# Two-expert-layer kernel: the fifth first-layer product as 64-row matmuls on two halves of the array

### What is the reference?

```python
# first layer of experts: one expert for a token
for e in range(8):
    mask = expert_idx == e
    h = np.maximum(x[mask] @ w1[e], 0.0)        # 192 -> 1024
    out[mask] = gate_w[mask, None] * (h @ w2[e])  # 1024 -> 192
# second layer: noisy logits, two experts for a token
for e in range(8):
    for k in range(2):
        mask = top2[:, k] == e
        out[mask] += top2_w[mask, k, None] * (np.maximum(x[mask] @ w1[e], 0.0) @ w2[e])
```

### What was edited?

The fifth matmul of a block, the low part of the weights by the stacked tokens, becomes a 64-row matmul by the high part of the tokens alone. Blocks of an even pair (0 and 2) take rows 0 to 63 of the array, blocks of an odd pair (1 and 3) rows 64 to 127, in alternation, each into its own bank. All eight stand together, between the second and the third pair. So pairs 0 and 1 are finished by them, while pairs 2 and 3 are opened by them. For this `x_h` becomes larger, and ScalarE writes two more 64x128 copies per slot: the high part in the half that does not hold it yet. The fourth matmul reads its 256 columns as two pieces of 128. The wait for the first weights of all four pairs now comes before the eight.

```diff
-        x_h = sb("x_h", [P, 2 * SLOT], f32r)
+        x_h = sb("x_h", [P, SLOT + 2 * SUBS * P], f32r)
+        low_tokens = [slice(SLOT + a * SUBS * P, SLOT + a * SUBS * P + P) for a in range(SUBS)]
+        low_swapped = slice(SLOT + P, SLOT + 2 * P)
+        x_stacked = x_h[:, SLOT:SLOT + 2 * SUBS * P].rearrange("p (a k t) -> p a k t", a=SUBS, k=2)[:, :, 0, :]
...
                     for a in range(SUBS):
-                        own = slice(a * DL, (a + 1) * DL)
-                        last = nc.scalar.activation(x_h[own, SLOT + a * P:SLOT + (a + 1) * P], bank[0][own, SLOT:SLOT + P], ACT.Copy)
+                        own, other = slice(a * DL, (a + 1) * DL), slice((1 - a) * DL, (2 - a) * DL)
+                        nc.scalar.activation(x_h[own, low_tokens[a]], bank[0][own, SLOT:SLOT + P], ACT.Copy)
+                        last = nc.scalar.activation(x_h[other, low_swapped], bank[0][own, SLOT:SLOT + P], ACT.Copy)
                     last.then_inc(xh_ready[m], 1)
...
-                        cols = slice(SLOT + a * P, SLOT + (a + 1) * P)
+                        cols = low_tokens[a]
                         last = V.tensor_tensor(x_h[other, cols], bank[0][own, SLOT:SLOT + P], x_h[own, cols], ALU.subtract)
...
-                        main, stacked = x_h[:, 0:SLOT], x_h[:, SLOT:2 * SLOT]
-                        T.matmul(dst, w1mh[:, f], main, start=True, stop=False)
+                        main = x_h[:, 0:SLOT]
+                        opens = i == 0 and p < PAIRS // 2
+                        T.matmul(dst, w1mh[:, f], main, start=opens, stop=False)
                         T.matmul(dst, w1mh[:, f], x_l[:], start=False, stop=False)
                         T.matmul(dst, w1ml[:, f], main, start=False, stop=False)
-                        T.matmul(dst, w1lh[:, f], stacked, start=False, stop=False)
-                        last = T.matmul(dst, w1ll[:, f], stacked, start=False, stop=True)
-                    last.then_inc(l1_done[m], 1)
+                        last = T.matmul(dst.rearrange("p (a t) -> p a t", a=SUBS), w1lh[:, f], x_stacked, start=False,
+                                        stop=(i == 1 and p >= PAIRS // 2))
+                    if p >= PAIRS // 2:
+                        last.then_inc(l1_done[m], 1)
+
+                def layer1_low(s, e):
+
+                    pe.wait_ge(w1_ready, PAIRS * (PART0[m] + e) + PAIRS)
+                    for first in range(0, PAIRS, 2):
+                        for i in range(2):
+                            for k in range(2):
+                                p, half = first + k, slice(k * DL, (k + 1) * DL)
+                                f = slice((2 * p + i) * P, (2 * p + i + 1) * P)
+                                last = T.matmul(bank[1 + p][:, i * SLOT:(i + 1) * SLOT], w1ll[half, f],
+                                                x_h[half, SLOT + k * P:SLOT + k * P + SLOT],
+                                                start=(i == 0 and first > 0), stop=(i == 1 and first == 0))
+                                if i == 1 and first == 0:
+                                    last.then_inc(l1_done[m], 1)
+
+                def layer1_all(s, e):
+                    for p in range(PAIRS):
+                        if p == PAIRS // 2:
+                            layer1_low(s, e)
+                        layer1(s, e, p)
```

More of the change, by code:

```diff
@@ L1239, in body @@
                 def body(s, e):
-                    for p in range(PAIRS):
-                        layer1(s, e, p)
+                    layer1_all(s, e)
                     second_half(s, e)
@@ L1251, in _ @@
                 transpose_rows(0)
-                for p in range(PAIRS):
-                    layer1(0, 0, p)
+                layer1_all(0, 0)
                 pe.wait_ge(tables_ready[m], 1)
```

### What does the profiler show before the change?

One profiled execution on the slowest core, in us unless ns is written; L12 is line 12 of the kernel. 1 busy time (PEld: TensorE's weight loads), 2 busy tenths in 40 slices (PEclk: granted clock), 3 DMA queues, 4 the chain that ended last, 5 costly groups with the idle time before them and its releaser, 6 DMA issues.

```text
span 1909.7 us, 51788 instructions
## 1 busy us (share of the span) xinstructions
PE 1867.5 (98%) x14089; PEld 1820.7 (95%) x14090; DVE 1250.3 (65%) x4149; ACT 932.8 (49%) x2557; POOL 970.1 (51%) x1471
## 2 busy tenths in 40 slices
PE   9978999999999999799999999999999999999998
PEld 6658999999999999799999999999999999999998
DVE  5777787877877778555655655655655656556555
ACT  5555465555555546344444544544444445445444
POOL 4888655554444444444444444444444444444444
PEclk9989999999999999899999999999999999999999
DMA  8735442424324233322312322322322322322211
GB/s 285 229 111 152 127 135 91 134 86 122 121 75 123 85 118 118 109 64 64 97 61 63 100 62 64 106 62 68 99 64 68 96 64 69 98 64 81 83 61 48
DMA packets 114051, 187.34 MB, mean 98 GB/s; under 512 B 21723, under 2 KB 88275, under 8 KB 111719
## 3 DMA queue, kind: packets, MB, share of 16 engines
q1 hardware_dynamic: 73943, 106.58, 18.7%
q0 software_dynamic: 39936, 79.95, 12.7%
q10 hardware_dynamic: 144, 0.49, 0.1%
HBM read 113.18 MB, written 77.88 MB: 100 GB/s over the span
## 4 chain that ended last, share of the span: by engine, by line
PE 85%; DVE 6%; issue 4%; POOL 3%; DVEq 1%; DMA 0%; ACT 0%; POOLq 0%; ACTq 0%; SPq 0%
PE bank L1222 24%; PE bank L1227 14%; PE bank L1201 8%; PE bank L1202 8%; PE bank L1204 8%; PE bank L1203 8%; PE bank L1205 8%; POOL rows_of_mixture L1321 2%; PE bank L1190 2%; PE bank L1064 2%; DVE h_l L903 1%; PE bank L1140 1%; PE bank L1191 1%; DVE w1ll L700 0%; PE bank L1127 0%
## 5 line engine op out<-in xcount | busy, mean ns | idle before, releaser
L1222 PE MATMUL bank<-w2hl,h_h 128*128 128x384 f32 (+1 forms) x2832 | 653.4, 352 | 3.5 <-DVE w2hl L705 2.2
L595 ACT ACTIVATE h_h<-bank 128x512 fp32r<-128x512 f32 x708 | 423.2, 598 | 284.8 <-PE bank L1205 278.4
L903 DVE SCALAR_TENSOR_TENSOR h_l<-bank,h_h 128x512 fp32r<-128x512 f32 x708 | 476.9, 688 | 117.1 <-ACT h_h L595 85.0
L1222 PEld LDWEIGHTS bank<-w2hl,h_h 128*128 128x128 f32 x2832 | 468.2, 189 | 5.6 <-issue 3.5
L1227 PEld LDWEIGHTS bank<-w2hl,h_l 128*128 128x128 f32 x2832 | 417.5, 190 | 1.8 <-DVE h_l L903 0.3
L1227 PE MATMUL bank<-w2hl,h_l 128*128 128x192 f32 (+1 forms) x2832 | 416.6, 269 | 0.0
L1201 PE MATMUL bank<-x_h,w1mh 128*128 128x256 f32 x1416 | 403.8, 285 | 5.4 <-DVE x_h L867 5.4
L1202 PE MATMUL bank<-x_l,w1mh 128*128 128x256 f32 x1416 | 402.1, 284 | 0.0
L1203 PE MATMUL bank<-x_h,w1ml 128*128 128x256 f32 x1416 | 400.4, 283 | 0.0
L1204 PE MATMUL bank<-x_h,w1lh 128*128 128x256 f32 x1416 | 400.2, 283 | 0.0
L1205 PE MATMUL bank<-x_h,w1ll 128*128 128x256 f32 x1416 | 397.4, 281 | 0.0
(11 more groups left out here) (207 smaller groups left out, 2023.5 us busy)
## 6 DMA issues: line engine op xcount, KB each, us to landing
rows<-rows_of_mixture SPq DMA_DIRECT2D x179, 208.0 KB, 2.7
raw<-in_w_of_both SPq DMA_DIRECT2D x18, 1024.0 KB, 5.6
raw<-in_w_of_both SPq DMA_DIRECT2D x18, 768.0 KB, 5.1
out<-zeros SPq DMA_DIRECT2D x61, 192.0 KB
x_in<-in_x SPq DMA_DIRECT2D x15, 768.0 KB, 5.5
raw<-in_moe_w_turned SPq DMA_DIRECT2D x8, 768.0 KB, 6.0
rows_of_mixture<-pad_rows SPq DMA_DIRECT2D x22, 208.0 KB, 2.1
rows_of_mixture<-x_in,pos POOLq DMA_INDIRECT x248
```

Source lines behind the costliest of these rows:

```text
L595: nc.scalar.activation(h_h[:, 2 * p:2 * p + 2, :].rearrange("p c t -> p (c t)"), bank[1 + p][:], ACT.Relu).then_inc(hh_ready[m], 1)
L903: V.scalar_tensor_tensor(h_l[:, 2 * p:2 * p + 2, :].rearrange("p c t -> p (c t)"), bank[1 + p][:], 0.0, h_h[:, 2 * p:2 * p + 2, :].rearran ...
L1222: T.matmul(dst, h_h[:, c, tok], both, start=(c == 0), stop=False)
```

### How fast was the old version?

| | |
|---|---|
| time, median of 3 runs | 1912.9 us (1911.37 to 1913.66) |
| the profiled execution's own time | 1911.67 us |
| its span | 1909.7 us |
| PE busy | 1867.5 us, 98% |
| PEld busy (weight loads) | 1820.7 us, 95% |
| DVE busy | 1250.3 us, 65% |
| ACT busy | 932.8 us, 49% |
| POOL busy | 970.1 us, 51% |
| chain that ended last | PE 85%, DVE 6%, issue 4%, POOL 3% |
| granted TensorE clock | 0.993 of full |

### Did it help?

The kernel now needs 0.55% more time.

The changed kernel took 1923.38 us (median of 5 runs, 1921.27 to 1925.79), the kernel before 1913.0 us (1911.37 to 1913.66): ratio 1.0055, 95% interval 1.0041 to 1.007. It is slower by about 10 us, where 43 us less was forecast. The profiled execution has a span of 1921.4 us.

The account below looks back on a forecast made before the run. TensorE, busy 98% of the span, was taken as the bound. Per slot 0.47 us saved less 0.2 us switching, net 0.27 us x 177 slots = 48 us, less 5 us at expert changes, about 43 us: 1870 us, range 1850 to 1905.

Parts of the forecast that it names:

- The overlap: Fifth products in layer 1: eight cost four pitches, 0.47 us, instead of 0.94 us per slot, so 0.47 us goes.
- the second term: Changes between 128-row and 64-row work, twice per slot: 0.2 us per slot for both comes back.
- the third: Around a change of expert: VectorE already ends the waits, a shorter TensorE gains nothing there; 5 us taken off.
- The bound: Where the change acts: TensorE bounds the kernel, busy 98% of the span, layer 1's matmuls without a gap.
- The way I had named for a slower kernel: Eight 64-row matmuls: weight loads set the pace, no overlap, switching adds 35 us, 1948 us; chance of slower 0.12.
- The late release: Pairs 0 and 1 released later, pair 0 by about 1.2 us; VectorE has room, layer 2 needs h_l after 5 us.
- The copies fit: ScalarE: the two extra copies, some 0.5 us, also fit in a plain slot.

### Why was the prediction wrong?

I had forecast 1870 us from three terms: 0.47 us per slot of 256 tokens saved by overlap, 0.2 us of it given back for changing over between 128-row and 64-row work, and 5 us lost around the changes of expert. The kernel took 1923.38 us. The overlap was right; the second term was half of what it is (0.2 us for 0.38), the third a fifth (5 us for 26). Of the 53 us between forecast and measurement the second term makes some 33 and the third some 21. That the kernel became slower than before, and not only less fast than forecast, is the third: gathering the eight matmuls in the middle of a slot lengthened the work around a change of expert by more than the plain slots gained.

- **The bound.** TensorE bounds the plain slots, as forecast: they became shorter by just what TensorE saved.
- **The halves overlap.** Eight 64-row matmuls on two halves run as four pairs at a pitch of 0.12 us, 0.48 us in all, against 0.95 us before. With all eight on one half each takes that pitch alone, and the kernel took 1994.89 us. The way I had named for a slower kernel, halves that don't overlap, was the wrong one.
- **Changing over costs 0.38 us, not 0.2.** I had read 0.14 us for the way out and 0.03 to 0.1 for the way in from a group of 64-row transposes ahead of the experts. In the slot each of the two changes costs 0.09 us ahead of the first matmul of the new kind, whose weight load starts only with it, and 0.10 more behind it. The same extra 0.10 us stands behind a matmul of the kernel before that had to wait (at 441.4 us: 0.45 us to the first of layer 1, 0.22 from it to the second, then 0.12). The loss behind the first matmul I had not counted as such. The rows that I read from hold it, if the starts are taken one by one: 0.09 us ahead of the four transposes (the last matmul ahead of them started at 63.19 us, not at about 63.24), 0.05 behind the first, 0.09 ahead of the next kind and 0.06 behind its first, 0.29 us in all. With the block cut in two, so that the array changes over twice as often, a plain slot took 0.35 us longer. The gain is thus 0.07 to 0.09 us per slot and not 0.27: 15 us and not 48.
- **The late release is not free.** I had argued that VectorE has room in a plain slot and that layer 2 needs the first low part only after 5 us. That holds in plain slots, and the delay of pair 0, the first two blocks of hidden values, was rightly sized (1.2 us forecast, 1.14 measured). What I had left out is ScalarE in the last slot of an expert: it also splits the next weights between the ReLUs, and its work for the next slot's transposes stands behind them, at 3.97 us into layer 1 before and at 5.11 after, past the end of layer 1. The slot grew from 10.03 to 10.72 us. With the eight in the middle as full 128-row matmuls and without the copies the kernel was already 13 us slower than before (ratio 1.0067), with no gain in plain slots.
- **The block waits for weights that the kernel before needed later.** I had put this at nothing. In the first slot of an expert in the first layer the block stands behind VectorE's split of the last fourth of the first weights. In one such slot (429 us) layer 1 opened 0.37 us later, as the tokens were split later, and the block lost 0.42 us more; such slots grew from 10.08 to 10.84 us. With that split moved forward, in the kernel with the block in another place (below), the slot took 10.15 us and not 10.82, and the slot behind it 11.7 and not 10.4. (That kernel also had the weight loads one slot later; by themselves they had left this slot as it was.)
- **The copies fit, but not for nothing.** The two extra copies alone, added to the kernel before, cost 4 us (ratio 1.0022). They hold up the split of the next tokens by VectorE, and with it the next expert's weight load.
- **An off-path wait turned up.** In the second layer the next expert's weight load moved nearer to the last two stores of the old expert, from 2.8 us ahead of the first to 1.7. From the end of the second store's issue to the gather that waits for it took 2.85 to 4.05 us at the seven changes, before 2.26 to 2.62, and layer 2 waited for the sum that VectorE makes of what is gathered: 5.8 us in four waits, before 1.1 in one. With the copies alone the load is 2.2 us ahead and the time 2.44 to 3.72 us. With the loads one slot later it is back at 2.27 to 2.49 us and those waits fell to 1.4 us, which shows the collision; the kernel's time did not fall (1926.35 us, ratio 1.006), since the load came 5 us too late for a short last group of the first layer.
- **The balance.** 15 us gained in plain slots and 12 us longer in span make 26 us lost. By place, from the starts of the slots in three traces, in us against the kernel before (each is one execution; that of the middle column was 5 us quicker than its median, that of the last 1.5 us slower):

```
                                  changed    eight in the middle,   two copies
                                  kernel     128 rows, no copies    alone
gain of a plain slot, all slots    -14.6         0.0                 0.0
last slot of an expert              +9.4        +7.0                 0.0
the slot behind it                  +7.6        +6.8                +0.2
the second behind it                +0.3        -2.4                +1.5
the third behind it, 2nd layer      +5.8        +0.1                +5.1
five slots between the layers       +2.4        -0.9                +0.8
first three slots                   +0.7        -0.3                +2.3
outside the slots                   +0.2        -0.1                -0.1
span                               +11.7       +10.3                +9.8
```

The place of the block accounts for 10 us of the 26 and the collision for 6, which the copies alone bring about nearly in full. The other 10 stand in the same slots: 6 at the changes, 3 between the layers, 1 at the start. With the copies alone 1.6, 0.8 and 2.3 us are found there; what makes the rest no run shows by itself, so that part of the cause stays open. Putting ScalarE's work for the next transposes ahead of one of its weight splits did not win it back (1930.82 us): the stall of the last slot moved to the slot behind, 4.8 us for 4.9, and the waits in the third slot behind grew by 9 us.

What settles it is the block in another place. Ahead of the first pair in all but the first slot of an expert, the same 64-row work made the kernel 0.28% faster than before (1908.71 against 1914.78 us) in place of 0.55% slower. With full 128-row matmuls in that place it is 0.55% slower than before (1921.1 against 1912.44 us), so there the 64-row form is worth some 16 us, and in the middle of the slot nothing clear. With the second layer's weight loads one slot later and the copies behind VectorE's signal it took 1902.64 us against 1912.44 (ratio 0.9947, 0.9933 to 0.9961), which beats both kernels. That is half of what the plain slots give there, 0.10 to 0.11 us in each of 177 slots, 19 us; half of the rest still goes in the first slots of an expert.

### What carries over to other kernels?

Price a change of the array's row form by the single starts around it, up to the second matmul behind it, and not by the duration of a group: here 0.38 us a round trip, three 128-row matmuls of 256 columns, so a block of eight that overlap in pairs keeps a fifth of what it saves. When matmuls are gathered in one block, what counts is when each bank is released, and it must be read in the slots that have extra work on the other engines, not in the plain ones. A block that opens the accumulation holds back the others less than one that closes it: here the last slot of an expert took 10.19 us with the first and 10.72 with the second.

### What did the runs show of the hardware?

- A weight load did not go ahead of its matmul across a change between 128 and 64 rows, in either direction, while in a plain row it starts 0.11 us ahead. Each change cost 0.19 us: 0.09 ahead of the first matmul of the new kind and 0.10 between it and the second.
- A 64-row matmul of 256 columns alone on its half costs 0.12 us, the same as one of 128 rows; only the pair is cheaper, 0.12 us for two that start 0.004 us apart. The Trainium skill (TensorE: Matmul & The Clock Gate, Why this matters for your kernels) says of a contraction of 32 rows that a single matmul takes the time of one of 128 and that the gain is the concurrency of tiles; these runs show the same for 64 rows.
- Two indirect stores with a weight load of 1 MB near them: from the end of the second's issue to the gather that waits for it took 2.85 to 4.05 us at seven changes of expert with the load issued 1.7 us ahead of the first store, 2.26 to 2.62 us with it 2.8 us ahead, and 2.27 to 2.49 us with the load in another slot.
